# Attention value matmuls: one tile later, ahead of the tile's turns

**Trace summary.** One profiled execution on the slowest core, in us unless ns is written; L12 is line 12 of the kernel. 1 busy time (PEld: TensorE's weight loads), 2 busy tenths in 40 slices (PEclk: granted clock), 3 DMA queues, 4 the chain that ended last, 5 costly groups with the idle time before them and its releaser, 6 DMA issues.

```text
span 986.2 us, 17893 instructions
## 1 busy us (share of the span) xinstructions
PE 885.7 (90%) x5873; PEld 805.5 (82%) x5873; DVE 621.5 (63%) x1041; ACT 494.4 (50%) x905; POOL 162.4 (16%) x176
## 2 busy tenths in 40 slices
PE   4888998999989817999999999999993899999998
PEld 3777887888878707898898989999882899999997
DVE  3788888888888784866767667576765424223322
ACT  2767676767667523755646565575654112011111
POOL 2223322232223111101111020111101211011000
PEclk9999999999999957999999999999997899999999
DMA  6112122132110046986878778697765120121000
GB/s 133 35 33 61 45 56 48 32 72 56 32 48 1 31 137 220 341 281 228 296 229 272 246 246 280 222 302 225 244 248 181 44 65 24 40 64 43 21 22 22
DMA packets 132206, 128.78 MB, mean 131 GB/s; under 512 B 58064, under 2 KB 103248, under 8 KB 132176
## 3 DMA queue, kind: packets, MB, share of 16 engines
q1 hardware_dynamic: 125488, 105.84, 34.8%
q0 software_dynamic: 6688, 22.55, 6.9%
HBM read 113.95 MB, written 14.42 MB: 130 GB/s over the span
## 4 chain that ended last, share of the span: by engine, by line
PE 74%; DVE 13%; issue 6%; ACT 3%; DMA 2%; POOL 1%; DVEq 0%; SPq 0%; ACTq 0%; POOLq 0%
PE ps L794 17%; PE ps L796 17%; PE ps L795 17%; PE ps L737 5%; PE ps L711 5%; PE ps L694 2%; PE ps L674 2%; DVE probsT_lo L1268 2%; PE ps L685 2%; PE ps L701 1%; PE ps L703 1%; PE ps L671 1%; DVE w_lo L1393 1%; PE ps L787 1%; DVE q_hl L1192 1%
## 5 line engine op out<-in xcount | busy, mean ns | idle before, releaser
L1393 DVE TENSOR_TENSOR w_lo<-raw,w_hi 128x1024 fp32r<-128x1024 f32 x152 | 182.2, 1223 | 73.1 <-ACT w_hi L1024 72.8
L1024 ACT CAST w_hi<-raw 128x1024 fp32r<-128x1024 f32 x152 | 155.5, 1051 | 49.8 <-PE ps L796 49.8
L794 PE MATMUL ps<-xT_hi,ffn_w_hi 128*128 128x256 f32 x432 | 123.3, 285 | 3.5 <-DVE xT_lo L1493 1.8
L795 PE MATMUL ps<-xT_lo,ffn_w_hi 128*128 128x256 f32 x432 | 122.8, 284 | 0.0
L796 PE MATMUL ps<-xT_hi,ffn_w_lo 128*128 128x256 f32 x432 | 122.7, 284 | 0.0
L794 PE MATMUL ps<-xT_hi,w_hi 128*128 128x256 f32 x384 | 109.9, 286 | 1.9 <-DVE xT_lo L1401 1.9
L796 PE MATMUL ps<-xT_hi,w_lo 128*128 128x256 f32 x384 | 109.7, 286 | 0.0
L795 PE MATMUL ps<-xT_lo,w_hi 128*128 128x256 f32 x384 | 109.7, 286 | 0.0
L1246 DVE TENSOR_REDUCE negmax<-ps 128x1 f32<-128x768 f32 x96 | 91.5, 954 | 25.7 <-PE ps L703 18.5
L1268 DVE TENSOR_TENSOR probsT_lo<-ps,probsT_hi 128x384 fp32r<-128x384 f32 x192 | 97.5, 549 | 10.1 <-ACT probsT_hi L991 9.3
L794 PE MATMUL ps<-w_hi,hT_hi 128*128 128x512 f32 x248 | 98.9, 399 | 2.8 <-DVE hT_lo L1451 2.8
(11 more groups left out here) (176 smaller groups left out, 1813.5 us busy)
## 6 DMA issues: line engine op xcount, KB each, us to landing
raw<-in_moe_w SPq DMA_DIRECT2D x152, 512.0 KB, 4.6
qk<-in_q SPq DMA_DIRECT2D x32, 192.0 KB, 2.9
expert_out<-y_sb POOLq DMA_DIRECT2D x12, 512.0 KB, 3.6
f_raw<-in_ffn_w SPq DMA_DIRECT2D x3, 1536.0 KB, 11.5
qk<-in_k SPq DMA_DIRECT2D x16, 192.0 KB, 3.3
vals<-in_v SPq DMA_DIRECT2D x16, 192.0 KB, 3.2
x<-x_pair SPq DMA_DIRECT2D x8, 384.0 KB, 3.1
out<-y_sb SPq DMA_DIRECT2D x6, 512.0 KB, 2.8
```

The source lines that it names most:

```text
L794: pe.matmul(dst, a_hi, b_hi, start=first, stop=False)
L795: pe.matmul(dst, a_hi, b_lo, start=False, stop=False)
L1024: act.copy(w_part(0, c), raw[:, c, :]).then_inc(s_split_a, 1)
L1393: dve.tensor_tensor(w_part(1, c), raw[:, c, :], w_part(0, c).bitcast(F32), ALU.subtract).then_inc(s_split_d, 1)
```

**Starting point.**

| what | value |
|---|---|
| median of 3 runs | 989.12 us (986.26 to 991.37) |
| profiled execution | 988.54 us, span 986.2 us |
| PE (matmul) busy | 885.7 us, 90% |
| DVE (VectorE) busy | 621.5 us, 63% |
| ACT (ScalarE) busy | 494.4 us, 50% |
| 160 to 310 us of the span (150 us of attention) | PE 135.8, DVE 123.7, ACT 103.4 us busy, granted clock 1.00 |

**Reference program.**

```python
q_assign = np.argmax(np.einsum('bhsd,hcd->bhsc', q_n, c_n), axis=-1)
k_assign = np.argmax(np.einsum('bhsd,hcd->bhsc', k_n, c_n), axis=-1)
mask = q_assign[:, :, :, None] == k_assign[:, :, None, :]
scores = scale * np.matmul(q, k.transpose(0, 1, 3, 2))
scores = np.where(mask, scores, -1000000000.0)
scores = scores - np.max(scores, axis=-1, keepdims=True)
attn = np.exp(scores)
attn = attn / (np.sum(attn, axis=-1, keepdims=True) + 1e-09)
return np.matmul(attn, v)
...
x = np.ascontiguousarray(attn_out.transpose(0, 2, 1, 3)).reshape(B * S, H * D)
x = _moe_ref(x=x, **moe_kwargs)
return _moe2_ref(x=x, **moe2_kwargs)
```

**Modification.** On TensorE the four value matmuls of a tile stand behind the scores and ahead of `m1` and the turns, where they stood behind the turns; and each part of a group is done one tile later (tiles 1, 2, 3 of the next group, counted from 0, in place of 0, 1, 2). On ScalarE the copy of a finished group moves from the last tile of the next group to the first tile of the group after that, still behind the casts. What is left over is done behind the last pair.

```diff
--- before.py
+++ after.py
@@ -723,12 +723,15 @@
 
             def pair(u):
                 for i in range(SLOTS):
-                    g = i // HT
                     m1, m2 = around(u, i)
 
                     pe.wait_ge(s_probs, SLOTS * u + i + 1)
                     if more_scores(u, i + 2) and not late(i):
                         scores(i + 2)
+                    if i >= HT + 1:
+                        half_outputs(u, (i - 1) // HT - 1, (i - 1) % HT)
+                    elif not isinstance(u, int) or u:
+                        half_outputs(u - 1, 3 if i else 2, (i - 1) % HT)
                     misc_use(m1)
 
                     for bank in range(2):
@@ -742,10 +745,6 @@
                         pe.wait_ge(s_mfree, around(u, i - 1)[0][0][-1] + 1)
                         pe.wait_ge(s_dup, 4 * u + (4 if i + 2 == QT else 6))
                         scores(i + 2)
-                    if g >= 1:
-                        half_outputs(u, g - 1, i % HT)
-                    elif not isinstance(u, int) or u:
-                        half_outputs(u - 1, 3, i % HT)
                     misc_use(m2)
 
             def half_outputs(u, g, part):
@@ -760,6 +759,7 @@
                     mm.then_inc(s_pv, 1)
 
             loop_pairs(pe, pair)
+            half_outputs(PAIRS - 1, 2, 2)
             for part in range(3):
                 half_outputs(PAIRS - 1, 3, part)
             misc_use(LAST_TURN)
@@ -993,13 +993,14 @@
                                  pt_bank[:, bank, 0:HALF].rearrange("p (k q) -> p k q", k=HT)
                                  ).then_inc(s_pth, 1)
                     misc_copy(m2)
-                    if i % HT == HT - 1:
-                        if i >= HT:
-                            copy_outputs(u, i // HT - 1)
+                    if i % HT == 0:
+                        if i >= 2 * HT:
+                            copy_outputs(u, i // HT - 2)
                         elif not isinstance(u, int) or u:
-                            copy_outputs(u - 1, 3)
+                            copy_outputs(u - 1, i // HT + 2)
 
             loop_pairs(act, pair)
+            copy_outputs(PAIRS - 1, 2)
             copy_outputs(PAIRS - 1, 3)
```

**After the run.** New time over old: 1.0121, so slower.

The changed kernel takes 1000.91 us (median of 4 runs, 999.93 to 1001.37), the kernel before 989.21 us beside it: ratio 1.0121, 95% interval 1.0107 to 1.0136, or about 12 us more. The profiled execution spans 999.1 us (before 986.2 us).

A forecast was written before the change was run, and what follows sets the result against it. No engine is full in attention; TensorE's order and its hand-overs to ScalarE and VectorE set the pace. 16.5 us cost - 7 us give-back + 0.7 us for the last group made about +10 us: 999 us, range 988 to 1009 us.

The forecast's parts named there:

- the value matmuls of tiles 4 and 10 slip by 1.1 us: In tiles 4 and 10, value matmuls wait for the finished group's copy behind ScalarE's casts: some 1.1 us later each.
- this happens 15 times and costs 16.5 us: The late value matmuls delay output turn, tile's turns and late scores, twice a pair, 15 times in all: 16.5 us.
- tiles 1 and 7 do not wait: In tiles 1 and 7 the cluster products stand in between, so no wait for the copy was expected.
- The give-back through earlier cluster products: Cluster products straight after the turns shorten VectorE's wait, 0.44 us each, one a head: at most 7 us over 16 heads.
- The 0.7 us that was added for the last group: A term of 0.7 us more for the last group, added to the sum.
- The strongest way to the other side: Loop slack behind tiles 4 and 10 swallows the slip, earlier cluster products remain: 982 us; faster by over 0.5% given 0.12.

**Why the prediction was right: the copy behind the casts, 15 times about 1 us.**

The main cause of the measured outcome: in the changed kernel the copy of a finished group out of the one PSUM bank of the value matmuls stands on ScalarE behind the casts of the tile just before the one where the next group's value matmuls stand. In tiles 4 and 10 of the twelve tiles of a pair of heads TensorE reaches those matmuls before the copy is done and waits: some 16 us in all, at 15 places, and 0.3 us at a sixteenth. Everything behind them (the turn of the finished outputs, the tile's turns, the late scores) goes out that much later, and VectorE's wait for the output turn grew from 4.3 to 17.7 us between 60 and 340 us. With the copies of tiles 3 and 9 alone moved ahead of the casts, and TensorE's order left as changed, the kernel took 985.65 us in place of 1000.91 us. With a second copy put in front of them it took 1007.47 us, and with the same second copy in tiles 0 and 6, where TensorE wants the bank later, 1000.57 us. This settles the cause.

Point by point:

- The prediction of about +10 us, 999 us, was made from the order of the engines' lists and from durations in the trace of the kernel before; +12 us was measured.
- That the value matmuls of tiles 4 and 10 slip by 1.1 us, because the copy goes between ScalarE's casts and its next exponential, was right. Measured were 1.04 us of idle time in most of these tiles and 1.06 us on average; in one pair TensorE took 3.30 us from the turns of tile 9 to those of tile 10, where it had taken 2.27 us.
- That this happens 15 times and costs 16.5 us was right in the count and a little high in the cost: the moved copies took 15.3 us away.
- That tiles 1 and 7 do not wait, because the cluster products stand between, held for every pair but the last, which has no cluster products in front of tile 7: there the value matmuls waited 0.3 us, and with the copies of tiles 3 and 9 moved ahead this one wait was left. A second copy in tiles 0 and 6 cost nothing.
- The give-back through earlier cluster products was named rightly and given as at most 7 us, and the sum took all of it. This is the term that was mis-sized most. With only the products put first, the kernel before took 986.38 us, about 3.4 us less (1.9 to 4.8 us). The sum took VectorE's whole wait for the products, 0.44 us a head, to go, and in the changed kernel it fell from 5.7 to 2.1 us over 13 heads, 0.28 us a head: though the products begin as soon as the turns end, they run 1.52 us, and VectorE is done with the turned probabilities 0.28 us before it can begin on them. With only the products put first they waited 0.25 us for another input too, the copy of the turned keys and queries.
- The 0.7 us that was added for the last group was not there: from the last tile's turns to the first step behind the attention both kernels take 8.5 to 8.6 us.
- The sum with sizes measured apart from the difference itself: 15.3 us of cost, which the moved copies take away, less 3.4 us, which the products put first give in the kernel before, is 11.9 us; the measured difference is 11.7 us by the medians and 12.0 us by the ratio. Each of the two sizes is uncertain by more than a microsecond, so the close agreement is partly luck. That the forecast came within 2 us is partly luck as well: the cost and the last group were taken some 2 us too high, which made up for about half of the 3.6 us by which the give-back was too high.
- The strongest way to the other side, that the loop would swallow the slip behind tiles 4 and 10 and 982 us would remain, did not come about. The loop has next to no slack there: taking away some 16 us of waiting gave 15.3 us, and adding 5.7 us of it (0.38 us in each of 15 places) cost 6.6 us by the medians, 5.7 us by the ratios.

The Trainium skill, in "Perfetto Trace Analysis", section "Matmuls", says that independent groups of matmuls should rotate through different PSUM banks, so that the copy out of one overlaps the matmuls of the next. This kernel has one bank for its value matmuls: the scores have four, the turns two, the helper uses one, and so all eight of the kernel's are taken. No run here gives the value matmuls a second bank, so the gain of the rule is not shown. What the traces show is the case without rotation: where the copy has a whole tile between two groups, as before, no value matmul waits for it, and where it has not, the wait is 1.04 us.

**What to carry to other kernels.**

When work on one engine is moved, follow the hand-over behind it too: where in the other engine's in-order list the instruction that frees the buffer stands, what it waits behind, and which instruction wants the buffer next. The single buffer without rotation worked in this kernel as long as its copy had slack; with the change 0.48 us of copy cost about 1 us at each of 15 places, because two casts that it did not need stood ahead of it, and moving it ahead of them turned 12 us lost into about 4 us won. When a wait is to be shortened by starting its producer earlier, look up how long the producer runs and what its other inputs are: they set how much comes back.

**What the runs showed of the hardware.**

Two copies of 128x384 from PSUM on ScalarE, each about 0.49 us long in the profile, started 0.37 us apart, and 15 added copies lengthened TensorE's wait by 0.38 us each. So in this kernel a copy behind another instruction of its engine added less to the chain than its duration in the rows; the 0.45 to 0.48 us that had been expected were too much.
